# Attention then MLP then experts: products with v in four bursts a head, outcome rounded a head later, another queue order

**Trace summary.** The page is one execution under the profiler, slowest core; times in us unless marked ns, Lnnn a source line. Parts: engine busy times, 40 slices in busy tenths (PEclk is TensorE's granted clock), DMA queues, the critical chain, the costliest instruction groups (busy, mean ns, idle before and its releaser), DMA issues.

```text
span 861.9 us, 16514 instructions
## 1 busy us (share of the span) xinstructions
PE 796.3 (92%) x5008; PEld 675.0 (78%) x5008; DVE 675.1 (78%) x1113; ACT 588.5 (68%) x1042; POOL 342.6 (40%) x304
## 2 busy tenths in 40 slices
PE   3699999999999849999999999998699999999996
PEld 2588787777777748899999999997578888888884
DVE  2477777767777369988779787785799999999982
ACT  1466666656656468877667767673299898889873
POOL 5153465345445212222222221220245676556452
PEclk9999999999999979999999999999899999999999
DMA  4555665566554233010000000006494111524940
GB/s 101 125 130 134 159 162 131 142 165 154 129 145 109 66 104 97 13 38 1 1 12 24 0 0 37 0 5 228 163 335 162 37 37 49 186 87 178 350 160 0
DMA packets 82308, 89.49 MB, mean 104 GB/s; under 512 B 34980, under 2 KB 58276, under 8 KB 82277
## 3 DMA queue, kind: packets, MB, share of 16 engines
q1 hardware_dynamic: 79236, 80.97, 32.4%
q0 software_dynamic: 3040, 8.13, 2.9%
HBM read 108.82 MB, written 8.18 MB: 136 GB/s over the span
## 4 chain that ended last, share of the span: by engine, by line
PE 62%; SPq 14%; DMA 8%; issue 6%; POOL 3%; ACT 2%; DVE 2%; POOLq 0%; ACTq 0%; DVEq 0%
PE ps_s L570 15%; PE ps_t L739 11%; PE ps_s L716 11%; PE ps_t L588 10%; DMA scale_row<-row_inverse_scratch 6%; SPq L299 5%; PE ps_o L588 5%; SPq L308 5%; SPq L293 3%; PE ps_s L725 2%; PE ps_t L498 1%; PE ps_o L512 1%; POOL qkT_hi L1308 1%; PE ps_s L483 1%; PE ps_o L703 1%
## 5 line engine op out<-in xcount | busy, mean ns | idle before, releaser
L1405 POOL TENSOR_TENSOR g_lo<-num_b,g_hi 128x384 fp32r<-128x384 f32 x64 | 66.1, 1033 | 219.4 <-ACT g_hi L854 139.9
L980 DVE TENSOR_REDUCE row_max<-ps_s 128x1 f32<-128x768 f32 x96 | 91.9, 957 | 61.9 <-PE ps_s L485 61.9
L1257 DVE TENSOR_TENSOR w_lo<-w_raw,w_hi 128x1024 fp32r<-128x1024 f32 x76 | 124.8, 1699 | 2.2 <-ACT w_hi L908 0.5
L781 ACT ACTIVATE probs<-ps_s,exp_bias,exp_scale 128x768 f32<-128x768 f32 x96 | 94.9, 989 | 16.7 <-DVE exp_bias L992 16.6
L570 PE MATMUL ps_s<-xT_hi,win_hi 128*128 (+1 forms) x256 | 88.0, 344 | 1.6 <-POOL win_lo L1349 1.6
L483 PE MATMUL ps_s<-k_mask,q_mask 76*128 76x384 f32 x192 | 76.8, 400 | 13.7 <-ACT probs L781 8.9
L787 ACT ACTIVATE probsT<-ps_t 128x384 f32<-128x384 f32 x96 | 46.9, 489 | 59.4 <-PE ps_t L498 59.2
L570 PE MATMUL ps_s<-xT_hi,win_lo 128*128 (+1 forms) x256 | 86.2, 337 | 0.0
L570 PE MATMUL ps_s<-xT_lo,win_hi 128*128 (+1 forms) x256 | 86.0, 336 | 0.0
L512 PE MATMUL ps_o<-probsT,v_raw 128*64 128x128 f32 x1152 | 84.1, 281 | 0.0
L498 PE MATMUL ps_t<-ident,probs 128*128 128x128 f32 x576 | 80.6, 277 | 0.6 <-DVE probsT L1008 0.6
(11 more groups left out here) (205 smaller groups left out, 2103.0 us busy)
## 6 DMA issues: line engine op xcount, KB each, us to landing
w_raw<-in_moe_w_dram SPq DMA_DIRECT2D x152, 512.0 KB
scale_row<-row_inverse_scratch SPq DMA_DIRECT2D x32, 191.8 KB, 3.5
win_raw<-in_moe_w_in_dram SPq DMA_DIRECT2D x16, 256.0 KB, 4.0
x_sb<-in_moe_w_out_dram SPq DMA_DIRECT2D x16, 256.0 KB, 2.7
qk_raw<-in_q_dram SPq DMA_DIRECT2D x16, 192.0 KB, 3.6
qk_raw<-in_k_dram SPq DMA_DIRECT2D x16, 192.0 KB, 3.9
k_mask<-qkT_hi SPq DMA_DIRECT2D x16, 192.0 KB, 2.8
q_mask<-qkT_hi SPq DMA_DIRECT2D x16, 192.0 KB, 3.2
```

The lines of the kernel that those rows point to most:

```text
L781: act.activation(probs[c % 2][:].rearrange("p (b n) -> p b n", b=2), ps_s[c % 2][:, :, 0:HALF], ACT.Exp, bias=exp_bias[:, c:c + 1], scale= ...
L980: dve.tensor_reduce(row_max[:, c:c + 1], ps_s[c % 2][:, :, 0:HALF], AX.XY, ALU.max).then_inc(maxed, 1)
L1257: dve.tensor_tensor(w1_lo[par][:, c, :], w1_raw[:, c, :], w1_hi[par][:, c, :].bitcast(F32), ALU.subtract).then_inc(w1_lo_made, 1)
```

**Timings so far.**

- median of 3 runs: 866.7 us (866.11 to 868.28)
- the profiled execution: 863.61 us, of which its span 861.9 us
- busy: TensorE, VectorE, ScalarE, GpSimd: 796.3, 675.1, 588.5, 342.6 us
- span of attention, to its last score product: 284.5 us
- granted TensorE clock, mean: 0.986

**Task.**

```
q_bucket = sum_j 2^j * (q @ proj > 0)_j          k_bucket likewise
scores = where(q_bucket == k_bucket, q @ k.T / 8, -1e9)
attn   = exp(scores - rowmax);  attn /= rowsum + 1e-9
x      = (attn @ v), heads side by side          # 1536 x 512
h      = x @ w_in                                 # 1536 x 2048
g      = P(h) / Q(h)                              # cubic over quadratic in |h|
x2     = g @ w_out                                # 1536 x 512
```

**Patch.**

1. `attend` is issued in four bursts a head: second half of block 1 in step 0, block 2 whole in step 2 (both of the head before), block 0 whole in step 3, first half of block 1 in step 5, ahead of the transposes. Before there were six of 12 products, one in each step.
2. `turn_qk` stands first in step 0 and last in step 3 (before: last in steps 0 and 2); `copy_qk` follows in steps 2 and 4.
3. `x_hi` of a head runs in step 3 of the head after next (before: step 5 of the next). GpSimd's order in a head is now qkT_hi, q_cross, the sum of 1e-9 (`add_eps`, before on VectorE), k_cross, scale_x, split_win, lo_of_x. The reciprocal moves to step 1.
4. SP's order is now place_masks, store_inverse, load_v, load_scale, load_win, load_qk, place_x, place_hi.
5. `xT_hi` and `xT_lo` become one tensor `xT` with hi and lo blocks of 128 tokens in turn, the staged outcome likewise, and `place_x` has two transfers instead of four. The moving operand of `mlp_up` is then three blocks of 128 with gaps.
6. At the end of attention the first three pieces of w_out are loaded before the last placing; the tiles are laid out so that the first blocks of `wout_hi` lie over the masks and crosses, and the waits for `x_out` go to ScalarE's step 4 and leave GpSimd; the last `x_hi` stands in step 1 of the MLP, the last `lo_of_x` behind the first `lo_of_g`.

```diff
-            xT_hi = sb("xT_hi", [P, CD * TOK], F32R)
-            xT_lo = sb("xT_lo", [P, CD * TOK], F32R)
+            xT = sb("xT", [P, CD, TILES, 2, P], F32R)
...
-                x_hi_st = [sb(f"x_hi_st{i}", [P, HALF], F32R) for i in range(2)]
-                x_lo_st = [sb(f"x_lo_st{i}", [P, HALF], F32R) for i in range(2)]
...
+                x_st = [sb(f"x_st{i}", [P, BLOCKS, 2, P], F32R) for i in range(2)]
...
             def place_x(i, par):
-                for parts, target in ((x_hi_st, xT_hi), (x_lo_st, xT_lo)):
-                    blocks = target[par * D:(par + 1) * D, :].bitcast(F32).rearrange(
-                        "p (q b g n) -> p q g b n", q=CD * NB, b=BLOCKS, g=2)
-                    where = bass.ds((i & (CD - 1)) * NB + ((i >> 2) & (NB - 1)), 1)
-                    for g in range(2):
-                        sp.dma_start(blocks[:, where, g, :, :], parts[par][g * D:(g + 1) * D, :].bitcast(F32).rearrange(
-                            "p (o b n) -> p o b n", o=1, b=BLOCKS)).then_inc(x_out[par], 16)
+                blocks = xT[par * D:(par + 1) * D, :, :, :, :].bitcast(F32).rearrange(
+                    "p c (q b g) l n -> p (c q) g b (l n)", q=NB, b=BLOCKS)
+                where = bass.ds((i & (CD - 1)) * NB + ((i >> 2) & (NB - 1)), 1)
+                for g in range(2):
+                    sp.dma_start(blocks[:, where, g, :, :], x_st[par][g * D:(g + 1) * D, :, :, :].bitcast(F32).rearrange(
+                        "p (o b) l n -> p o b (l n)", o=1)).then_inc(x_out[par], 16)
...
-            def finish_head(i, par, placing=True):
+            def attention_head(i, par, m0=2, more=True, more_qk=True):
                 m = 2 * i + par
-                hold(sp, inverted, m + 1)
-                store_inverse(par)
-                if placing:
-                    hold(sp, x_lo_made, START + m)
-                    place_x(i if par else i - 1, 1 - par)
-                    hold(sp, x_scaled, m)
-                hold(sp, inv_out, 16 * (m + 1))
-                load_scale(par)
-            def attention_head(i, par, first=False, more=True, more_qk=True):
-                m = 2 * i + par
-                if not (first and par == 0):
-                    finish_head(i if par else i - 1, 1 - par, placing=not first)
+                if m0 > 0:
+                    if more or par == 0:
+                        hold(sp, masked, m + 2)
+                        hold(sp, scored, QT * m)
+                        place_masks(1 - par)
+                    hold(sp, inverted, m)
+                    store_inverse(1 - par)
                     if more or par == 0:
...
                         load_v(m + 1, 1 - par)
+                    hold(sp, inv_out, 16 * m)
+                    if m0 > 1:
+                        hold(sp, x_scaled, m - 1)
+                    load_scale(1 - par)
+                    if more or par == 0:
+                        hold(sp, win_lo_made, m)
+                if more or par == 0:
+                    load_win(m + 1, 1 - par)
                 if more and more_qk:
...
                     load_qk(m + 4, par)
-                if not (first and par == 0):
-                    hold(sp, win_lo_made, m)
-                if more or par == 0:
-                    load_win(m + 1, 1 - par)
+                if m0 > 1:
+                    hold(sp, x_lo_made, START + m - 1)
+                    place_x(i - 1, par)
...
-                    hold(sp, masked, m + 3)
-                    place_masks(par)
+            def load_wout(f):
+                sp.dma_start(x2_sb[f % GT][:], wout_rows[f]).then_inc(wout_in[f % GT], 16)
             for par in range(2):
-                attention_head(0, par, first=True)
+                attention_head(0, par, m0=par)
             with sp.Fori(1, PAIRS - 2) as i:
...
                 attention_head(PAIRS - 1, par, more=False)
-            finish_head(PAIRS - 1, 1)
-            sp.wait_ge(x_lo_made, START + HEADS)
-            place_x(PAIRS - 1, 1)
-            for f in range(NF):
-                if f >= GT:
-                    sp.wait_ge(wout_lo_made, f - GT + 1)
-                sp.dma_start(x2_sb[f % GT][:], wout_rows[f]).then_inc(wout_in[f % GT], 16)
+            for f in range(GT):
+                load_wout(f)
+            sp.wait_ge(inverted, HEADS)
+            store_inverse(1)
+            sp.wait_ge(inv_out, 16 * HEADS)
+            sp.wait_ge(x_scaled, HEADS - 1)
+            load_scale(1)
+            for par in range(2):
+                sp.wait_ge(x_lo_made, START + HEADS - 1 + par)
+                place_x(PAIRS - 1, par)
+            for f in range(GT, NF):
+                sp.wait_ge(wout_lo_made, f - GT + 1)
+                load_wout(f)
             def store_x2(g):
...
-            def attend(i, c, part):
-                n, par, b = STEPS * i + c, c // QT, (c % QT) // 2
+            def attend(i, par, b, part):
+                n = STEPS * i + QT * par + 2 * b
...
                         mm = pe.matmul(ps_o[g * D:(g + 1) * D, b * P:(b + 1) * P], v_raw[par][:, t, :],
-                                       probsT[(c + g) % 4][:, t, :], start=(t == 0), stop=(t == QT - 1))
+                                       probsT[(QT * par + 2 * b + g) % 4][:, t, :], start=(t == 0), stop=(t == QT - 1))
...
+                par, cc = c // QT, c % QT
+                here, ahead = there(i, c), there(i + 1, 0)
+                before = (i, 0) if par else (i - 1, 1)
+                past = there(i, c - QT)
+                if cc == 0 and ahead:
+                    turn_qk(i + 1, par, 0)
+                if cc == 2 and past:
+                    attend(*before, 2, 0)
+                    attend(*before, 2, 1)
+                if cc == 5 and here:
+                    attend(i, par, 1, 0)
                 if there(i, c - 1):
                     turn_probs(*at(i, c - 1), first=isinstance(i, int) and STEPS * i + c == 1)
-                part = (c + 1) % 2
-                if there(i, c - 3 - part):
-                    attend(*at(i, c - 3 - part), part)
+                if cc == 0 and past:
+                    attend(*before, 1, 1)
+                if cc == 3 and here:
+                    attend(i, par, 0, 0)
+                    attend(i, par, 0, 1)
                 if there(i, c + 2):
                     scores(*at(i, c + 2))
-                if there(i + 1, 0):
-                    if c % QT in (0, 2):
-                        turn_qk(i + 1, c // QT, c % QT // 2)
-                    if c % QT == 4:
-                        hash_qk(i + 1, c // QT)
+                if cc == 3 and ahead:
+                    turn_qk(i + 1, par, 1)
+                if cc == 4 and ahead:
+                    hash_qk(i + 1, par)
...
                 for c in range(CD):
-                    cols = bass.ds(c * TOK + g * GN, GN)
+                    blocks = bass.ds(g * GT, GT)
                     w = (slice(None), c, slice(f * P, (f + 1) * P))
-                    for n, (a, b) in enumerate(((win_hi, xT_hi), (win_hi, xT_lo), (win_lo, xT_hi))):
-                        mm = pe.matmul(h_bank[f % 4], a[w], b[:, cols], start=(c == 0 and n == 0),
+                    for n, (a, l) in enumerate(((win_hi, 0), (win_hi, 1), (win_lo, 0))):
+                        mm = pe.matmul(h_bank[f % 4], a[w], xT[:, c, blocks, l, :], start=(c == 0 and n == 0),
                                        stop=(c == CD - 1 and n == 2))
...
             for par in range(2):
-                pe.wait_ge(x_out[par], 16 * START + 64 * (PAIRS // NB))
+                pe.wait_ge(x_out[par], 16 * START + 32 * (PAIRS // NB))
-            step(PAIRS, 1)
+            step(PAIRS, 2)
-            step(PAIRS, 2)
...
             for par in range(2):
-                pe.wait_ge(x_out[par], 16 * START + 64 * PAIRS)
+                pe.wait_ge(x_out[par], 16 * START + 32 * PAIRS)
             with pe.Fori(0, GROUPS - 1) as g:
...
                 act.wait_ge(x_scaled, 2 * i + par + 1)
-                act.wait_ge(x_out[par], 16 * START + 64 * i)
-                act.activation(x_hi_st[par][:], x_raw[par][:], ACT.Copy).then_inc(x_hi_made, 1)
+                act.wait_ge(x_out[par], 16 * START + 32 * i)
+                act.activation(x_st[par][:, :, 0, :], x_raw[par][:].rearrange("p (b n) -> p b n", b=BLOCKS), ACT.Copy).then_inc(x_hi_made, 1)
             def step(i, c):
+                par, cc = c // QT, c % QT
                 if there(i, c):
                     exp_scores(i, c)
+                if cc in (2, 4) and there(i + 1, 0):
+                    copy_qk(i + 1, par, cc // 2 - 1)
                 if there(i, c - 1):
                     copy_probs(*at(i, c - 1))
-                if c % QT in (1, 3) and there(i + 1, 0):
-                    copy_qk(i + 1, c // QT, c % QT // 2)
-                done = (i, 0) if c >= QT else (i - 1, 1)
-                if c % QT == 2 and there(i, c - QT):
-                    evict_x(*done)
-                if c % QT == 5 and there(i, c - QT):
-                    x_hi(*done)
```

(61 more changed lines are left out.)

**Outcome.** Change in run time: -3.2%.

The change makes the kernel faster: 839.18 us median (838.47 to 839.78, 4 runs) against 866.4 for the kernel before on the same chip, ratio 0.9681 with a 95% interval of 0.9664 to 0.9698. The prediction said 842.7. The profiled execution took 839.78 us, span 837.9, granted clock 0.979; before, 863.61 and 861.9.

The account below looks back on a forecast made before the run. A loop through SP, DMA and GpSimd, about 16.8 us a head, was taken to bound attention over TensorE's 15.81. Gains of 16.8 + 7.8 = 24.6, said as 24, took 866.7 to 842.7 us; range 834 to 854.

Parts of the forecast that it names:

- The loop: Attention: the cycle through SP, DMA and GpSimd, about 16.8 us a head against TensorE's 15.81, is cut; 9.7 us gained.
- The bursts: TensorE in attention: three fewer switches into half-array products a head save 0.95 us, over 15.3 heads 14.5 us; upper bound 1.0.
- E: The last score product on TensorE, at the end of attention: 284.48 us before, forecast near 267.7.
- one excursion: TensorE going in and out of the two-half-array products: 0.08 + 0.15 + 0.10 = 0.33 us each time.
- The stall at the mask: TensorE, step 0: turn_qk, now first, waits 0.4 us a head for VectorE's mask, 14 times; 5.6 us given back.
- Other waits: TensorE's waits for VectorE's copies between transposes and for the eviction before attend of block 0: 0.1 us a head, 1.5 us.
- The start: First head: turn_qk, now before the third scores, is held by the load to 32; 0.3 us lost.
- Together 16.8 forecast: Attention's net gain up to the last score product: 9.7 + 14.5 - 5.6 - 1.5 - 0.3 = 16.8 us.
- The passage: From attention to the MLP: 11.0 us won at the first down product, 3.2 lost waiting for w_out; 7.8 us gained.
- The moving operand: mlp_up's operand in three runs of 128 values instead of one of 384: cost taken as 0, upper bound 23 us.
- others take over the pace: Rival, attention: VectorE and ScalarE hold the old 15.8 us pace, burst saving lost; gain 17, time 849.5 us; chance 0.17.
- The loop did not re-form: Rival, attention: the loop through SP re-forms at 16.8 us a head, only the passage gains; 859 us; chance 0.04.

Follow-up runs that it names:

- Experiment 2: The changed kernel with six attend bursts of twelve products a head again, one a step; 849.14 us, ratio 0.9819.
- experiment 10: The changed kernel with GpSimd's scaling put back ahead of its rounding of the next queries and keys; 841.38 us, ratio 0.9726.
- experiment 11: The changed kernel with ScalarE's x_hi back in step 5 of the next head instead of step 3 a head later; 882.35 us, ratio 1.0191.
- experiment 4: The changed kernel with turn_qk of step 0 behind the six transposes instead of ahead of them; 834.42 us, ratio 0.9639.
- experiment 5: The changed kernel with VectorE's mask rows ahead of its copies of the probabilities in step 5; 834.09 us, ratio 0.9635.
- experiment 1: The kernel before with only the four bursts and the new places of turn_qk and copy_qk; 871.06 us, ratio 1.0067.

**Why the prediction was right, point by point.**

**The loop, 9.7 us: right.** Experiment 2 has all of it, at a constant 15.81. Experiments 10 and 11 show that the edits which I counted in one sum do not divide: with GpSimd's old order the loop is 15.7 long and binds again, and with the early rounding a head takes 17.25 to 18.8.

**The bursts, 14.5 us: right, by two errors that cancel.** They are worth 1.09 a head, not 0.95, but over some 13 heads, not 15.3: from E of experiment 2 to that of experiment 4 it is 14.2 us. That 1.09 is over the 1.0 I gave as upper bound. The size of one excursion was misread in its parts. Six transposes directly ahead of scores take 0.57 (155.86 to 156.43) and not the 0.66 I took, so the first part is 0.17 (0.74 less 0.57), not 0.08. A burst of 24 takes 1.46 (157.32 to 158.78) where one of 12 takes 0.81: 0.16, as read. The first score product takes 0.26 even without a burst ahead of it (156.43 to 156.69) and 0.28 behind one: 0.02, not 0.10. Together 0.35, and three of them are 1.05 of the 1.09.

**The stall at the mask, 5.6 us: right** (0.43 a head; E moves by 5.3 in experiment 4). Of the 0.43, 0.36 are the standing still, and 0.06 that `turn_qk` itself takes 0.39 behind it (153.10 to 153.49) and 0.33 without it.

**Other waits, 1.5 us: they did not come.** With the stall removed, the pace of 14.72 is TensorE's own work, and leaves no room for them.

**The start, 0.3 us: too small.** It is 1.6 in experiment 2 and 1.4 in after. The load holds `turn_qk` up to 32.16, as forecast, and that alone would be 0.2. But the third block of scores now stands behind `turn_qk`, and so behind the load; the kernel before made this block while the load was still under way. First before, then after:

```profile
23.80 0.68 PE L483 MATMUL ps_s<-k_mask,q_mask 76*128 76x384 f32 x1
```

```profile
32.69 0.67 PE L486 MATMUL ps_s<-k_mask,q_mask 76*128 76x384 f32 x1
```

The block takes 1.42 us there (32.69 to 34.11, its products 0.32 apart at a granted clock of 0.50). That is the size of what is missing; no run has this order put back alone.

**Together 16.8 forecast, 17.0 measured;** E forecast at 267.7, found at 267.49. That it is so near is luck in part: the 1.3 us too little for the start and the 1.5 for waits that did not come cancel.

**The passage, 7.8 us: 7.15.** The first down product was forecast at E + 17.7 and is there. The stall was put at 4.5 and is 4.95. The second is 0.4 late and the fourth 1.3: ScalarE waits a further 2.4 us for `w_out` at 301.80, which I had not laid out.

**The moving operand, 0: right** (0.173 to 0.175 a product). By this the upper bound of 23 us is refuted. The rule of the Trainium skill, page "SBUF — State Buffer", section "Door 1: The DMA port swizzle", agrees with the trace here.

**What failed: the step from the profiled execution to the median.** The profiled time came out as forecast (839.6, found 839.78). I then took the gain to be the same in the medians, with before's 3.1 us over its profiled run. Before's profiled execution was shorter than each of its four timed ones; after's is 0.6 above its median. So the median is 839.2 and not 842.7, and the gain in the medians is 27.2 us where the traces show 24.0.

**The rivals.** That others take over the pace is refuted by 15.15, and by 14.72 in experiments 4 and 5: VectorE and ScalarE follow even that. The loop did not re-form in after; experiment 1 shows the loss that it makes where the bursts come without the new order.

**What to carry to other kernels.**

The same edit, the grouped bursts, costs 5.5 us up to E on the kernel before and gains 8.9 us with the new order: speed up an engine only once no loop through other queues is longer than its own path, and measure the two parts together. A pace that holds for some heads and then worsens is a lead being used up. The heads that it lasts for, times what the loop is longer than TensorE's path, come to about the same in three kernels, an estimate from their paces: 5 x 0.95 = 4.8 us in before, 3 x 1.6 = 4.8 in experiment 1 (taking the loop of before), 8 x 0.55 = 4.4 in experiment 10. So a lead that lasts long means a loop that is only a little too long. When an instruction is moved to the front of a queue, look at what it waits for: here a mask that was 0.4 us late took 0.43 of the 1.09 us a head that the bursts gave, and a swap of two instructions gets it back.

**What the runs showed of the hardware.**

Going in and out of the products on two half arrays costs 0.36 us each time here (1.09 a head for three, experiments 2 and 4).

The granted clock fell to 0.50, the 1.2 GHz level, behind TensorE waits of 2.02 us (experiment 11, from 208.60) and 2.48 us (experiment 1, from 113.20), with score products 0.32 apart, not 0.18, and behind the 4.16 us ahead of after's second down product (down products 0.42 to 0.43 apart, not 0.23). In experiment 1 it stayed there for 3.3 us with TensorE busy throughout. At the full 2.4 GHz the same work would take about half of that, an estimate from the two distances, so this wait of 2.48 us cost some 1.5 us more.

GpSimd's addition on six values a partition took 0.25 to 0.27 us; the prediction allowed 0 to 1.01. On VectorE, in before, the same addition took anything from 0.16 to 1.80 us, 12.7 us over the 16 heads. The long ones end with a GpSimd instruction that was running when they began; VectorE, then GpSimd:

```profile
159.59 1.61 DVE L1000 TENSOR_SCALAR sum_eps<-row_sum 128x6 f32<-128x6 f32 x1
```

```profile
159.35 1.82 POOL L1315 TENSOR_TENSOR q_cross<-qkT,qkT_hi 64x768 fp32r<-64x768 f32 x1
```

The first ends at 161.20, the second at 161.17. Twelve of the sixteen took over 0.25 us, and each of these ended within 0.04 us of the end of a GpSimd instruction. What the move to GpSimd alone is worth in time was not tried.
